# Clustered attention and two feed-forward networks on one core: two PSUM banks for the last value products, and four weight chunks rounded and split at other places

### Which function is being tuned?

```python
def _attn_ref(q, k, v, centroids):            # B=2, H=8, S=768, D=64; 16 clusters a head
    q_assign = argmax(q_n . c_n)              # nearest centroid of each query, and of each key
    k_assign = argmax(k_n . c_n)
    scores = where(q_assign == k_assign, q @ k.T / sqrt(D), -1e9)
    attn = softmax(scores)                    # with + 1e-9 in the denominator
    return attn @ v
def _moe_ref(x, w_in, w_out, a, b):           # x: 1536 x 512, w_in: 512 x 2048, w_out: 2048 x 512
    h = x @ w_in
    P = a[0] + a[1] * h + a[2] * h * h + a[3] * h * h * h
    Q = 1.0 + abs(b[0]) * abs(h) + abs(b[1]) * h * h
    return (P / (Q + 1e-6)) @ w_out
def _moe2_ref(x, w_in, w_out):
    h = x @ w_in
    return (h - tanh(h)) @ w_out
# out = _moe2_ref(_moe_ref(attention as 1536 x 512))
```

### Which lines change?

Five things change. The value products of half heads 28 and 30 go into `pr_ps` in place of `pv_ps`, and from half head 29 on the first product waits for the addition two half heads back (half head 28 waits for a copy out of `pr_ps`). The transpose of the last row inverses goes into bank `s1b`, and its copy is waited for before `hidden(3)` in place of inside `output(0)`. ScalarE rounds chunk 1 at query tile 81 in place of 80 and chunk 3 at 87 in place of 88. VectorE splits chunk 5 ahead of tile 1 of the first FFN in place of behind tile 2. ScalarE rounds chunk 6 inside tile 1 in place of behind tile 2, and VectorE splits it inside tile 1 in place of inside tile 3.

```diff
--- before.py
+++ after.py
@@ -235,6 +235,7 @@
         unit_order = first + [gu for k in range(TILES) for gu in early_at[k] + late_at[k]]
         copy_order = [gu for gu in unit_order if gu[1] != SIM]
         unit_bank = {(g, u): b for g, u, b in FIRST_UNITS}
+        unit_bank[HEADS - 1, RZ] = "s1b"
         bank_before, last_in = {}, {"pr": "cent"}
         for gu in unit_order:
             bank = unit_bank.setdefault(gu, "pr")
@@ -264,8 +265,14 @@
         hot0_sim, hot0 = (s_ps[0][:, 1, at:at + 2 * T * C].rearrange("p (t c) -> p t c", c=C) for at in (0, 2 * T * C))
         hot0_nat = [probs[i][:, :].rearrange("p (t x) -> p t x", x=P) for i in (1, 2)]
 
+        FREE_BANK = HALVES - 4
+
+        def value_bank(hh):
+
+            return pr_ps if hh >= FREE_BANK and hh % 2 == 0 else pv_ps
+
         LAST_PAIR = PAIRS - 1
-        ACT_CHUNK_AT = {78: 0, 80: 1, 84: 2, 88: 3, 95: 4}
+        ACT_CHUNK_AT = {78: 0, 81: 1, 84: 2, 87: 3, 95: 4}
         POOL_CHUNK_AT = {80: 0, 83: 1, 86: 2, 92: 3}
 
         def x_cols(pair, half):
@@ -288,7 +295,7 @@
         ROUND_AT = {n: [n + 4] for n in range(3, NF - 4)}
         ROUND_AT |= {N1 - 2 * EARLY + 2 * i: [NF + i] for i in range(EARLY)}
         ROUND_AT |= {N1 + i: [NF + EARLY + 2 * i, NF + EARLY + 2 * i + 1] for i in range((NF - EARLY) // 2)}
-        DVE_SPLIT_AT = {c - 3: c for c in range(PRELOAD + 2, NF)}
+        DVE_SPLIT_AT = {1: PRELOAD + 2} | {c - 3: c for c in range(PRELOAD + 3, NF)}
         DVE_SPLIT_AT |= {N1 - 2 * EARLY + 2 * i + 1: NF + i for i in range(EARLY)}
         DVE_SPLIT_AT |= {N1 + i + 1: NF + EARLY + 2 * i for i in range((NF - EARLY) // 2)}
         POOL_SPLIT_AT = {N1 + i: NF + EARLY + 2 * i + 1 for i in range((NF - EARLY) // 2)}
@@ -633,7 +640,7 @@
                 hp = hh // 2 % 2
                 act.wait_ge(pv_done, hh + 1)
                 act.wait_ge(xf_done, hh)
-                act.activation(pv_part[D * hp:D * hp + D, :], pv_ps[D * (1 - hp):D * (1 - hp) + D, 0:HALF],
+                act.activation(pv_part[D * hp:D * hp + D, :], value_bank(hh)[D * (1 - hp):D * (1 - hp) + D, 0:HALF],
                                ACT.Copy).then_inc(part_done, 1)
 
             def copy_x(pair, half):
@@ -700,6 +707,8 @@
                     evict(EVICT_AT[n])
                 if n >= 1:
                     g_high(n - 1)
+                if n == 1:
+                    round_weights(PRELOAD + 2)
 
                 act.wait_ge(w_done, n + 1)
                 act.activation(c, b, ACT.Ln, bias=coef[:, 6:7]).then_inc(ln_done, 1)
@@ -749,7 +758,6 @@
                 g_high(n - 1)
 
             copy_x(LAST_PAIR, 0)
-            round_weights(PRELOAD + 2)
             for n in range(3, N2):
                 if n < N1:
                     tile1(n)
@@ -874,7 +882,8 @@
                 dve.wait_ge(part_done, hh + 1)
                 if s % 2 == 0 and s >= 4:
                     dve.wait_ge(x_lo_done, 2 * (s // 2 - 2) + half + 1)
-                dve.tensor_tensor(xf[2 * (s // 2 % 2) + half][rows, :], pv_ps[rows, 0:HALF], pv_part[rows, :],
+                dve.tensor_tensor(xf[2 * (s // 2 % 2) + half][rows, :], value_bank(hh)[rows, 0:HALF],
+                                  pv_part[rows, :],
                                   ALU.add).then_inc(xf_done, 1)
 
             head_0_hot()
@@ -967,6 +976,7 @@
                     dve.wait_ge(cent_dve, 3)
                     tile1(0)
             add_halves(HALVES - 2)
+            split_weights(PRELOAD + 1)
             tile1(1)
             tile1(2)
 
@@ -980,7 +990,6 @@
                 if n in DVE_SPLIT_AT:
                     split_weights(DVE_SPLIT_AT[n])
 
-            split_weights(PRELOAD + 1)
             for n in range(3, N2):
                 if n < N1:
                     tile1(n)
@@ -1085,13 +1094,17 @@
                 if part == 0:
                     pe.wait_ge(pt_lo_done, 2 * k)
                     pe.wait_ge(v_split, s + 1)
-                    if hh > 0:
+                    if hh == FREE_BANK:
+                        wait_copied(pe, HEADS - 3, RZ)
+                    elif hh > FREE_BANK:
+                        pe.wait_ge(xf_done, hh - 1)
+                    elif hh > 0:
                         pe.wait_ge(xf_done, hh)
                     else:
                         wait_copied(pe, 2, SIM)
                 for c in (2 * part, 2 * part + 1):
                     for pt in (pt_hi, pt_lo):
-                        last = pe.matmul(pv_ps[:, 0:HALF], v2[s % 2][:, c, :], pt[half][:, c, :],
+                        last = pe.matmul(value_bank(hh)[:, 0:HALF], v2[s % 2][:, c, :], pt[half][:, c, :],
                                          start=(c == 0 and pt is pt_hi), stop=(c == T - 1 and pt is pt_lo))
                 if part == HT - 1:
                     last.then_inc(pv_done, 1)
@@ -1144,8 +1157,6 @@
                 for m in range(OC):
                     if n == 0 and m == 2:
                         pe.wait_ge(xf_done, HALVES)
-                    if n == 0 and m == 3:
-                        wait_copied(pe, HEADS - 1, RZ)
                     if f == 0 and 0 < block_n <= NB:
                         pe.wait_ge(x2_lo_done, KT * (block_n - 1) + m + 1)
                     elif f == 0 and block_n > NB:
@@ -1180,6 +1191,7 @@
                 if k >= TILES - 3:
                     pe.wait_ge(exp_done, TILES - (1 if k < TILES - 1 else 0))
                     hidden(k - (TILES - 3))
+            wait_copied(pe, HEADS - 1, RZ)
             hidden(3)
             for k in range(TILES, TILES + HT):
                 values(k)
```

### Where does the old version spend its time?

One profiled execution on the slowest core, in us unless ns is written; L12 is line 12 of the kernel. 1 busy time (PEld: TensorE's weight loads), 2 busy tenths in 40 slices (PEclk: granted clock), 3 DMA queues, 4 the chain that ended last, 5 costly groups with the idle time before them and its releaser, 6 DMA issues.

```text
span 803.2 us, 11576 instructions
## 1 busy us (share of the span) xinstructions
PE 787.2 (98%) x4100; PEld 678.3 (84%) x4100; DVE 502.9 (63%) x777; ACT 503.8 (63%) x964; POOL 310.0 (39%) x346
## 2 busy tenths in 40 slices
PE   8899999999999999999999999999999999999998
PEld 8899999999988777887888888888888888888886
DVE  3788888888878699999877888976211111121111
ACT  4888988988899778888666777767322222222222
POOL 5646566575664342222222222217522222222221
PEclk7999999999999999999999999999999999999999
DMA  5344444334220342000000021125000100010001
GB/s 149 87 118 117 103 123 112 92 100 110 65 74 26 99 132 79 26 1 1 0 1 1 0 80 53 53 75 161 1 0 1 53 0 1 1 41 12 1 1 53
DMA packets 40265, 44.26 MB, mean 55 GB/s; under 512 B 4976, under 2 KB 30480, under 8 KB 40208
## 3 DMA queue, kind: packets, MB, share of 16 engines
q1 hardware_dynamic: 40064, 43.49, 19.4%
q10 hardware_dynamic: 144, 0.03, 0.0%
HBM read 29.40 MB, written 3.19 MB: 41 GB/s over the span
## 4 chain that ended last, share of the span: by engine, by line
PE 81%; DVE 11%; ACT 4%; DMA 1%; SPq 1%; issue 1%; POOL 0%; DVEq 0%; ACTq 0%; POOLq 0%
PE y_ps L1160 27%; PE h_ps L1137 26%; PE s_ps L1066 7%; PE pv_ps L1094 7%; PE pt_ps L1077 7%; PE pr_ps L1027 2%; PE pr_ps L1009 2%; DVE f_a L929 2%; DVE w_lo L890 2%; DVE f_t L935 2%; DVE f_bc L933 2%; DVE f_bc L916 2%; DVE f_t L921 1%; DVE f_t L920 1%; SPq L350 1%
## 5 line engine op out<-in xcount | busy, mean ns | idle before, releaser
L560 POOL TENSOR_TENSOR g_lo<-f_t,g_hi 128x512 fp32r<-128x512 f32 x96 | 125.2, 1304 | 369.0 <-ACT g_hi L668 369.0
L976 DVE TENSOR_TENSOR f_t<-h_ps,f_a 128x512 f32<-128x512 f32 x48 | 33.2, 692 | 203.4 <-ACT f_a L746 203.4
L1137 PE MATMUL h_ps<-x_hi,w_hi 128*128 128x512 f32 x384 | 149.5, 389 | 1.3 <-DVE w_lo L890 1.3
L1137 PE MATMUL h_ps<-x_lo,w_hi 128*128 128x512 f32 x384 | 149.4, 389 | 0.0
L1137 PE MATMUL h_ps<-x_hi,w_lo 128*128 128x512 f32 x384 | 149.4, 389 | 0.0
L668 ACT ACTIVATE g_hi<-f_t 128x512 fp32r<-128x512 f32 x96 | 60.8, 633 | 139.3 <-PE y_ps L1160 123.4
L867 DVE TENSOR_TENSOR pt_lo<-pt_ps,pt_hi 128x384 fp32r<-128x384 f32 x192 | 98.8, 550 | 20.4 <-ACT pt_hi L627 18.8
L627 ACT ACTIVATE pt_hi<-pt_ps 128x384 fp32r<-128x384 f32 x192 | 84.6, 491 | 23.0 <-PE pt_ps L1077 22.2
L854 DVE TENSOR_REDUCE nmax<-s_ps 128x1 f32<-128x768 f32 x96 | 91.1, 949 | 3.9 <-PE s_ps L1066 3.8
L620 ACT ACTIVATE probs<-s_ps,nmax 128x768 f32<-128x768 f32 x96 | 86.8, 905 | 2.8 <-DVE nmax L854 2.7
L1137 PEld LDWEIGHTS h_ps<-x_hi,w_hi 128*128 128x128 f32 x384 | 72.1, 188 | 16.7 <-DVE w_lo L890 1.8
(11 more groups left out here) (137 smaller groups left out, 1523.6 us busy)
## 6 DMA issues: line engine op xcount, KB each, us to landing
w_raw<-in_moe_w_in_dram SPq DMA_DIRECT2D x32, 256.0 KB, 2.8
w_raw<-in_moe_w_out_dram SPq DMA_DIRECT2D x32, 256.0 KB, 3.1
ka<-qk_b SPq DMA_DIRECT2D x32, 192.0 KB, 3.1
raw_q<-in_q_dram SPq DMA_DIRECT2D x16, 192.0 KB, 2.7
raw_k<-in_k_dram SPq DMA_DIRECT2D x16, 192.0 KB, 3.0
raw_v<-in_v_dram SPq DMA_DIRECT2D x16, 192.0 KB, 3.0
qk_b<-qa SPq DMA_DIRECT2D x16, 192.0 KB, 2.6
rz<-z_rows SPq DMA_DIRECT2D x16, 192.0 KB, 3.4
```

The source lines that it names most:

```text
L560: pool.tensor_tensor(g_lo[n % 2][:, :], f_t[n % 2][:, :], g_hi[n % 2][:, :].bitcast(F32), ALU.subtract).then_inc(g_lo_done, 1)
L976: dve.tensor_tensor(f_t[n % 2][:, :], h_ps[n % 4][:, :], f_a[n % 2][:, :], ALU.subtract).then_inc(g_done, 1)
L1137: last = pe.matmul(h_ps[n % 4][:, :], w[f][:, ws], x[:, cols], start=(kt == 0 and i == 0), stop=(kt == KT - 1 and i == 2))
```

### How fast was the old version?

| | before |
|---|---|
| median of the runs | 801.04 us |
| the profiled execution's own time | 804.98 us |
| its span | 803.2 us |
| TensorE matmul busy | 787.2 us (98%) |
| VectorE busy | 502.9 us (63%) |
| ScalarE busy | 503.8 us (63%) |
| GpSimd busy | 310.0 us (39%) |
| granted TensorE clock, mean | 0.993 |

### What was predicted before the run?

TensorE and VectorE were taken to set the pace in turn between 265 and 303 us. The bank's 1.26, chunk 5's 1.1 and chunk 6's 0.2 made 2.6 us off 801.04: 798.4 us, range 797.2 to 799.9.

### Did it help?

New time over old: 0.9934, so faster.

The kernel after takes 796.39 us (median of 7 runs, 795.45 to 799.66) against 801.04 us before (7 runs, 800.11 to 805.24). The ratio is 0.9934, with a 95% interval of 0.9917 to 0.9952.

A forecast was written before the change was run, and what follows sets the result against it.

The forecast's parts named there:

- chunk 5's split ahead of tile 1: First FFN, VectorE: moving this split of 1.22 us leaves about 0.1 us of delay, so VectorE gains 1.1 us.
- a gap of 1.34 us: VectorE's wait for ScalarE, right after the rounding that begins at 278.35 us; said to take the 1.22 us split.
- Chunk 1 one query tile later: ScalarE's rounding at query tile 81 instead of 80: the forecast sum has no term for it.
- The second bank: Value products of half head 30: removes TensorE's 1.26 us wait for the addition, and everything behind moves 1.26 us.
- the chunks' landing move with TensorE: Loads of chunks 4 to 6, issued after the value products, hang on TensorE's order and move with it by 1.26 us.
- Chunk 6: Tile 1: adds 1.05 us to ScalarE, VectorE's split fills most of that wait, tile 3 loses its split: 0.2 us.
- VectorE as the limit behind the first tiles: Between 265 and 303 us TensorE and VectorE alternate in setting the pace; VectorE is 4.93 of 5.00 us busy.
- TensorE's last two stalls: TensorE's waits of 1.77 us for the rest of chunk 5 and 1.29 us for g_lo, both called VectorE's backlog.
- the 4.87 us of stalls: TensorE's four waits between 265 and 303 us, idle time said to be enough to give back the 2.6 us.
- what is won by tile 4 stays won: Behind the waits TensorE is full, VectorE nearly so (10.00 and 9.72 of 10 us), so the gain lasts to the end.
- The strongest way to the other side: Tile 1: chunk 6 not landed, or its 1.05 us delays other work; about 802 us, chance of slower 0.03.
- The other signs that it named: Tile 1: chunk 6's 1.05 us delays the last addition or g; VectorE slowed beside GpSimd (1.52 us against 0.75).

### Why was the prediction wrong in size and right in direction?

The kernel became 4.65 us faster (801.04 to 796.39 us) where 2.6 us were forecast. The mechanisms named were there, but one part of the change was not in the sum at all and another was sized too small. The main cause of the gain is the split of chunk 5, which left VectorE's list ahead of tile 3: 1.86 us. The times of single parts below are differences of starts inside one trace each, since the timed runs scatter by more.

- **Main cause, chunk 5's split ahead of tile 1: forecast 1.1 us, measured 1.9 us.** With this move alone the kernel took 799.10 us (ratio 0.9960), and the stretch from the first FFN product to the end lost 1.86 us. The forecast put the split (1.22 us) into a gap of 1.34 us in which VectorE waited for ScalarE, with 0.1 us of delay. It missed that the split had pushed VectorE's next operation beside GpSimd's g_lo, where it took 1.78 us in place of 0.74. The kernel before with that g_lo cut to one column, which leaves out part of one product, was 1.01 us shorter over the same stretch, with nothing else moved. The delay was 0.3 us by the end of tile 2 and not 0.1, since the gap had to hold 1.8 us: in the kernel after the split ran beside GpSimd's split of chunk 4 and took 1.80 us. So 1.15 + 1.03 - 0.32 = 1.86 us.
- **Chunk 1 one query tile later: left out of the sum, measured 0.95 us.** The forecast looked only behind 265 us and, without a reason, took the new places of chunks 1 and 3 for nothing. ScalarE's rounding of chunk 1 (1.05 us) stood right ahead of its copy of half a value product, and TensorE waited 1.23 us there for the addition. With chunks 1 and 3 alone moved the kernel took 800.19 us (ratio 0.9975), and with chunk 1 alone the same stretch of the trace was 0.94 us shorter (2.70 us between two exponentials in place of 3.64).
- **The second bank: forecast 1.26 us, measured 1.5 us.** Alone it gave 799.52 us (ratio 0.9979) and 1.50 us less between the last exponential and the first FFN product. In that run 0.64 us were lost again behind it, with a weight chunk that landed late; in the kernel after they were not, which is partly luck: the forecast had the chunks' landing move with TensorE, and among seven kernels with the bank chunk 5 came at the earliest in this one.
- **Chunk 6: forecast 0.2 us, measured 0.25 us alone**, and 0.2 to 0.5 us as the last part put in. Right by the traces; the timed runs (ratio 0.9994, 0.9979 to 1.0008) cannot tell it. That it would need chunk 5 beside it, which I thought in between, was wrong: the pair gave 2.02 us, the two alone 1.86 and 0.25.
- **VectorE as the limit behind the first tiles: right.** The forecast laid TensorE's last two stalls to VectorE's backlog and counted what VectorE would gain, not the 4.87 us of stalls. With the last addition moved ahead of chunk 6's split, TensorE's remaining stall of 1.52 us became stalls of 0.64, 0.75 and 0.43 us and the end did not come sooner (525.86 us behind the first FFN product, against 525.57). With GpSimd's three last jobs of the attention cut to one column besides, which leaves out part of the computation, VectorE's operations beside them were no longer slowed and the end came 1.32 us sooner (524.54 us). The forecast also held that what is won by tile 4 stays won: from tile 5 on all fourteen kernels that were traced take the same 482.73 to 482.79 us to the last g_lo. But TensorE, which it called full behind that, waits once more for VectorE at the end of the first block, 1.02 us before and 0.95 us after.
- **The strongest way to the other side did not happen.** Chunk 6 had landed: ScalarE rounded it without a wait. The other signs that it named did come: the last addition was later, TensorE's wait for it grew from 0.55 to 1.52 us, and VectorE's two splits took 1.80 and 1.68 us beside GpSimd in place of 1.22. The longer wait cost nothing, since VectorE was the limit.

The four sizes, 1.86 + 0.95 + 1.50 + 0.25 = 4.56 us, make up the measured 4.65 us to within 0.1 us. Of the 2.05 us by which the forecast was short, 0.95 are chunk 1's, 0.76 chunk 5's and 0.24 the bank's. The failed steps are the one that gave VectorE 1.1 us for chunk 5, which measured 1.86, and the one that put the move of chunk 1 at nothing, which measured 0.95.

### What carries over to other kernels?

Price every hunk of a change, also the one-number moves in a table of places: a 1 us filler on one engine cost next to nothing at one place here and 0.94 us more at another, according to whether the next instruction in that engine's order is one that another engine waits for. When an operation leaves an engine's list, look at what stood right behind it and beside which GpSimd operation it ran, since the one behind may lose its slowing too. A visible stall of TensorE is worth only what the other engines can follow; swap the order once to see if the stall moves or goes. And find the mark from which all variants run alike, since what a variant is worth is settled ahead of it.

### What did the runs show of the hardware?

VectorE's operations with two SBUF inputs stretch beside GpSimd: the 128x512 form went from 0.74 us to 1.78 beside g_lo and to 1.52 beside the normalising, and the 128x1024 split from 1.22 to 1.80 us beside GpSimd's own split. Those that read h from PSUM did not stretch beside g_lo. In the kernel after, both at once:

```profile
285.33 0.69 DVE L929 TENSOR_TENSOR f_t<-f_t,h_ps 128x512 f32<-128x512 f32 x1
286.05 0.75 DVE L930 SCALAR_TENSOR_TENSOR f_t<-f_t,coef,h_ps 128x512 f32<-128x512 f32 x1
...
285.38 1.30 POOL L567 TENSOR_TENSOR g_lo<-f_t,g_hi 128x512 fp32r<-128x512 f32 x1 [4.60 <-ACT g_hi L675]
```

The Trainium skill, page "SBUF — State Buffer", section "SBUF: two separate sides", says that VectorE and GpSimd share a pair of ports under an exclusive lock for a whole instruction, and that a VectorE operation with two SBUF inputs is among those that take it against a GpSimd operation that reads SBUF. The traces agree: 1.78 us against 0.74, and no stretch with an input in PSUM. They also fit the whole instruction: g_lo ran from 293.20 to 294.74 us, and the VectorE operation that began at 293.51 us ended at 295.29, 0.55 us behind it. Moving two of GpSimd's jobs to VectorE won back 0.28 us, since they cost 1.10 us there where the slowing had cost 1.42.

TensorE's granted clock stood at 0.50, its lower level of 1.2 GHz, from about 11 to 20 us of the span in some executions, and the mean of the whole execution was 1.00 in others of the same kernel. TensorE was busy throughout (2.00 of 2.00 us in each window of 2 us). Just before the clock fell it had waited, in the kernel before:

```profile
8.32 0.84 PE L1009 MATMUL pv_ps<-cq,qa 128*128 128x32 f32 x6 [0.69 <-ACT cq L651]
```

This wait is 0.69 or 0.75 us in the six traces in which the clock fell and 0.47 or 0.64 us in the eight in which it did not. Whether the wait sets it off was not tried. The exponential of tile 73 begins at 208.4 to 208.6 us in the three traces with the clock at 0.50 up to 20 us, at 207.3 and 207.5 us in two where it rose at about 17 us, at 205.5 us in one where it rose at about 13 us, and at 204.2 to 205.6 us in the others, so the full length costs some 3 to 4 us.

The transfers of the weight chunks scatter from one trace to the next: ScalarE, which waited for chunk 5 in all fourteen, began to round it over a range of 0.5 us in the kernels without the second bank and of 1.1 us in those with it. That is as large as the smaller parts of this change.
